# Loads of the first three experts' weights, asked for in another order

### What is the reference?

```python
x = attention(q, k, v, beta)                 # (3072, 384)
x = np.maximum(x @ w_in, 0) ** 2 @ w_out     # w_in 384 x 2048
do = x @ w_skip > 0                          # tokens that compute
xc = x[do]; e_idx = argmax(xc @ w_gate); gate_w = softmax(xc @ w_gate)[e_idx]
for e in range(8):                           # w1[e] 384 x 1024, w2[e] 1024 x 384
    h = np.maximum(xc[e_idx == e] @ w1[e], 0)
    y[e_idx == e] = gate_w * (h @ w2[e])
out = x.copy(); out[do] = xc + y
```

### What does the change do?

SP issues expert 0's load alone, waits for it and counts it. Then it waits for the first gather's landing and issues the loads of experts 1 and 2, one behind the other, before it waits for expert 1's weights and counts those. From expert 3 on the loop is as before.

```diff
-            for e in range(BUFS - 1):
-                load(e)
-            sp.wait_ge(gathered, 16)
-            load(BUFS - 1)
+            load(0)
             for e in range(NE):
+                if e == 1:
+                    sp.wait_ge(gathered, 16)
+                    load(1)
+                    load(2)
                 if e == BUFS:
                     sp.wait_ge(routed, 1)
                 if e >= BUFS:
                     sp.wait_ge(y_ready, number(sp, sizei[0:1, e - BUFS + 1:e - BUFS + 2], SLOTS) + 1)
                     load(e)
                 sp.wait_ge(w_loaded[e % BUFS], 64 * (e // BUFS) + 64)
                 sp.sem_inc(w_ready, 1)
```

### What did one profiled run look like?

One profiled execution on the slowest core, in us unless ns is written; L12 is line 12 of the kernel. 1 busy time (PEld: TensorE's weight loads), 2 busy tenths in 40 slices (PEclk: granted clock), 3 DMA queues, 4 the chain that ended last, 5 costly groups with the idle time before them and its releaser, 6 DMA issues. The chain is left out here.

```text
span 1065.2 us, 23793 instructions
## 1 busy us (share of the span) xinstructions
PE 963.7 (90%) x8819; PEld 817.3 (77%) x8820; DVE 597.3 (56%) x1121; ACT 490.3 (46%) x874; POOL 287.3 (27%) x263
## 2 busy tenths in 40 slices
PE   5789999999999499999999999999981399999996
PEld 3578888888888378888888888888860288888986
DVE  6577777777775376544545445445436144444543
ACT  3466666666667355434434434443330133333332
POOL 5656666666653000000000000000001122332322
PEclk9799999999999799999999999999995699999999
DMA  6222333333211588466675665655549977771260
GB/s 145 46 46 76 77 77 76 76 77 77 62 33 32 149 277 302 169 244 218 207 237 177 222 222 192 235 198 206 209 183 349 382 264 281 264 260 50 63 237 13
DMA packets 97271, 178.69 MB, mean 168 GB/s; under 512 B 7866, under 2 KB 66546, under 8 KB 97200
## 3 DMA queue, kind: packets, MB, share of 16 engines
q1 hardware_dynamic: 93968, 170.33, 48.4%
q0 software_dynamic: 2944, 6.75, 1.9%
q10 hardware_dynamic: 288, 0.61, 0.2%
HBM read 111.14 MB, written 68.92 MB: 169 GB/s over the span
## 5 line engine op out<-in xcount | busy, mean ns | idle before, releaser
L931 DVE TENSOR_TENSOR g<-r 128x512 f32<-128x512 f32 x96 | 66.5, 693 | 187.8 <-ACT r L871 187.3
L871 ACT ACTIVATE r<-bank_d 128x512 f32<-128x512 f32 x96 | 57.4, 598 | 221.7 <-PE bank_d L980 221.7
L978 PE MATMUL bank_d<-xh,wi_l 128*128 128x512 f32 x288 | 116.2, 403 | 13.3 <-DVE wo_l L916 13.3
L1331 POOL MEMSET xg<- 128x393 f32 x1 | 0.4, 427 | 467.8 <-POOLq L719 467.8
L978 PE MATMUL bank_d<-gh,wo_l 128*128 128x512 f32 x288 | 114.6, 398 | 0.0
L979 PE MATMUL bank_d<-xl,wi_h 128*128 128x512 f32 x288 | 114.4, 397 | 0.0
L980 PE MATMUL bank_d<-xh,wi_h 128*128 128x512 f32 x288 | 114.2, 397 | 0.0
L980 PE MATMUL bank_d<-gh,wo_h 128*128 128x512 f32 x288 | 113.7, 395 | 0.0
L979 PE MATMUL bank_d<-gl,wo_h 128*128 128x512 f32 x288 | 113.6, 394 | 0.0
L298 ACT ACTIVATE P<-bank_a 128x512 f16<-128x512 f32 x120 | 66.9, 600 | 86.5 <-PE bank_a L575 86.5
L428 DVE TENSOR_TENSOR yh<-bank_a,ch 128x512 f16<-128x512 f32 x144 | 92.5, 683 | 20.9 <-PE bank_a L557 20.9
(11 more groups left out here) (184 smaller groups left out, 2182.4 us busy)
## 6 DMA issues: line engine op xcount, KB each, us to landing
er<-w SPq DMA_DIRECT2D x48, 512.0 KB, 5.1
w_high<-eh SPq DMA_DIRECT2D x48, 512.0 KB, 2.7
w_low<-el SPq DMA_DIRECT2D x48, 512.0 KB, 3.9
w1h<-w_high SPq DMA_DIRECT2D x8, 1536.0 KB, 6.8
w1l<-w_low SPq DMA_DIRECT2D x8, 1536.0 KB, 10.5
w2h<-w_high SPq DMA_DIRECT2D x8, 1536.0 KB, 14.7
w2l<-w_low SPq DMA_DIRECT2D x8, 1536.0 KB, 18.8
x_rows<-row SPq DMA_DIRECT2D x24, 196.5 KB, 3.3
```

Of the source, the lines that this page charges most:

```text
L871: nc.scalar.activation(r[:, f % 2], bank[:, f % 4, :], ACT.Relu).then_inc(r_done, 1)
L931: nc.vector.tensor_tensor(g[:, f % 2], r[:, f % 2], r[:, f % 2], ALU.mult).then_inc(g_done, 1)
L978: mm(dst, al, bh, start=first, stop=False)
```

### How fast was the old version?

| what | value |
|---|---|
| median of 3 runs | 1066.61 us (1065.84 to 1068.45) |
| the profiled execution's own time | 1067.05 us |
| its span in the profile | 1065.2 us |
| PE busy | 963.7 us (90%) |
| DVE / ACT / GpSimd busy | 597.3 / 490.3 / 287.3 us |
| mean DMA rate over the span | 168 GB/s |
| experts' stage begins | about 801 us |

### What was expected?

The prediction took TensorE's waits for SP as the bound: the second `up` gains 2.5 us, the slow clock takes back about 2.1, leaving about half a microsecond. It forecast 1066.0 us, between 1063.0 and 1069.5.

### Did it help?

New time over old: 1.0032, so close to no change.

The changed kernel takes 1069.94 us, median of 18 runs, against 1066.53 us for the kernel before in as many runs: a ratio of 1.0032, 95% interval 1.0023 to 1.0041, some 3.4 us slower. One of the changed kernel's 18 runs fell into a slow state (1609.51 us at a mean granted clock of 0.555) and is left out of the ratio. The forecast was 1066.0 us, no change, between 1063.0 and 1069.5 us. The profiled execution took 1070.02 us, its span 1068.2 us (before 1065.2 us). The experts' stage began 0.6 us later in this trace than in that of before (801.54 against 800.94 us, GpSimd's first instruction of it), ahead of anything that the edit touches.

What follows compares the result with a forecast made beforehand.

Steps and rivals of the forecast that it cites:

- with slack before their slots: Loads after expert 1's: they move by a few microseconds and still land before their slots need them.
- the sum: Second `up`: 2.5 us gained by starting earlier, about 2.1 us lost to the slow clock, about half a microsecond left.
- the prediction's own 849 us for expert 1: Expert 1's load: starts at 828, fourth issue up to 2.3 us later, landing 18.8 us after that, about 849.
- the first gather land near 828 us: First gather, no longer sharing queues with a second load: 3.2 us instead of 5.86, so it lands near 828.
- the second `up` start near 848.5 us: Second slot, expert 1: its `up` starts near 848.5 instead of 851.07, a gain of 2.5 us.
- the clock fall in the wait: TensorE's ten-microsecond wait for expert 1: granted clock falls, some 4.3 us at half speed cost the second `up` about 2.1 us.
- The way to a slower time that the prediction named: Loads 1 and 2 share queues: expert 1 four microseconds later, cold `up`, about 1070 us; 0.14 for slower by over 0.3%.

### Why was the prediction wrong?

The prediction was 1066.0 us, between 1063.0 and 1069.5; the changed kernel took 1069.94. The main cause: the change puts off the loads of the second and third expert until the first gather has landed, and expert 2's weights, which the third slot needs, arrive 10.7 us later (864.65 instead of 853.9 us). In the kernel before they had 6.9 us to spare, since the third slot's `up` began at 860.75. The rest of the delay, 3.9 us, and the quarter of a microsecond from the landing to the first matmul make up the 4.2 us by which that `up` starts later. With the late loads alone the kernel became 9.4 us slower; with the early count alone, and the loads left where they were, 6.0 us faster. The change does both, and the loss is the larger. That the late loads cost the time is shown by these two runs. They delay the third slot on two paths that end within about half a microsecond: through expert 2's late weights, and through expert 1's, which are counted late and start the second `up` late on a slow clock. Lifting the late count of expert 1 alone gained nothing; no run brings in expert 2's weights early alone.

- The step that failed: the prediction said that later loads move by a few microseconds, "with slack before their slots", and put the sum together from the second slot alone. It named the second slot's expert and not the third's. Experts 0 and 1 have one slot each, so expert 2 begins with slot three. Its load was to land a whole load after expert 1's. By the prediction's own 849 us for expert 1, and 6.3 MB at the 402 GB/s that the kernel before moved from 821 to 828 us, that is about 849 + 16 = 865 us; the trace shows 864.65.
- The prediction had the first gather land near 828 us and the first `up` start near 830: right, 828.41 and 830.74 us. The gather took 3.12 us with the queues quiet, against 5.86 us before. That gain never reached the end, because the wait moved to the second slot: 13.90 us.
- It had the second `up` start near 848.5 us: 852.16. Expert 1's weights landed at 847.9, a microsecond ahead of the sum, but SP stood in its last issue for expert 2, 8.57 us long, until 851.87. The kernel before had shown this hold, 8.87 us on the third load's last issue, and the prediction used it for the past and forgot it for the future. Putting only this right would have gained nothing: with ScalarE counting expert 1 in SP's place, the second `up` began at 847.61 us and the third at 864.18, still behind expert 2's weights, and the kernel took 1071.71 us.
- On the hold: in the changed kernel's row of eight issues the fourth took 1.10 us, the fifth 8.55 and the eighth 8.57. The Trainium skill's page "Perfetto Trace Analysis", section "DMA Instruction — HWDGE (DVE, Sync)", says that the profiled span of such an issue covers the wait for the descriptor generator and the making of the descriptors, not the moving of the data; the trace agrees, the 1.10 us issue landed 18.0 us after it began.
- It had the clock fall in the wait, at a cost of about 2.1 us: the mechanism was right. The granted clock was 0.50, the 1.2 GHz level, in the idle stretch from 842 to 852 us and until about 857.9, so the second `up` took 6.91 us (852.16 to 859.07) instead of 4.32 (851.07 to 855.39): 2.6 us. The Trainium skill's page "TensorE: Matmul & The Clock Gate", section "What's actually happening", has it that "the default state is throttled, and activity releases the throttle"; the trace agrees, with 0.50 in the idle stretch and 0.91 as the mean from 857 to 862 us, with TensorE at work. In the changed kernel these 2.6 us don't reach the end by themselves either, since the third slot would have waited for its weights.
- The way to a slower time that the prediction named, loads 1 and 2 sharing the queues, did not happen: expert 1 landed at 847.9 us although expert 2's transfers were queued behind it. The outcome was about as slow as that rival's 1070 us, but for another reason, the order of landing itself.

### What carries over to other kernels?

Before a load is put off, list for every buffer when it lands and when it is first read, for all the buffers and not only the next one: here some seven microseconds at 15 GB/s, where the kernel before ran at 402 GB/s, moved the landing of the second load behind them by 10.7 us. Take a count or a signal out from behind a row of DMA issues where its data is there, but leave the issues as early as they were; here that half alone gave 6.0 us, and speeding one small gather by 2.7 us at the price of idle queues lost more than it won. Where two limits fall within a microsecond of each other, lifting one can gain nothing: with expert 1 counted by ScalarE, free of SP's issues, the third slot's `up` still began 63.4 us into the stage.

### What did the runs show of the hardware?

An issue on SP can hold its engine for microseconds while earlier transfers are in flight: 8.55 to 8.57 us on two of the eight issues in a row, and the eight together kept SP from 828.43 to 851.87 us. What SP was to signal in that time waited: expert 1's weights, there at 847.9 us, were counted 4 us later. The last issue for expert 2 was let go as that load's first transfer landed: at 851.87 us, with the landing at 831.06 + 20.7 = 851.8 us, and in the kernel before at 841.85, with the landing at 830.66 + 11.1 = 841.8 us; that these belong together is a reading of the two times and not tested. Not every issue shows this: the last one for expert 1 in the changed kernel took only 1.10 us.

Starting work earlier need not end it earlier. With expert 1 counted by ScalarE the second `up` began 3.8 us earlier in the stage, and the same landing of expert 2's weights found TensorE idle for 5.39 us instead of 0.24; the granted clock was low, at a mean of 0.57 in the four microseconds from 864 us, and the third `up` ran 1.5 us longer. That kernel took 1071.71 us against 1069.94 for the changed one; their ratios to the kernel before overlap (1.0036 to 1.0077 and 1.0023 to 1.0041), so the longer `up` is shown, and the longer kernel is not.
